# Two tiles of a dense layer's first product in one PSUM bank

## The diff under test

Two neighbouring tiles, f = 2p and 2p + 1, now write the two halves of one 2 KB bank, `pM[p % 2]` in place of `pM[f % 2]`, and the bank is waited for once a pair. Sigmoid, product, high half and low half each take 512 columns at once, in the gap that holds the pair's second tile. `sig` and the `g32` ring grow in columns; the ring holds 2 pairs in place of 4 tiles. The semaphores count pairs (FP = 8 a part).

```diff
-    GR = 4
+    FP = FT1 // 2
+    GR = 2
...
-            sig = ab("sig", [128, 2, TM], F32)
-            g32 = ab("g32", [128, GR, TM], F32)
+            sig = ab("sig", [128, 2, 2 * TM], F32)
+            g32 = ab("g32", [128, GR, 2 * TM], F32)
...
+        def pairs(gap):
+
+            return [f // 2 for f in tiles(gap) if f % 2]
...
                     for f in tiles(gap):
+                        pair, col = divmod(f, 2)
...
-                        if f < 2:
-                            pe.wait_ge(s_x2lo_ready, n * KD + f + 1)
-                        pe.wait_ge(s_g32_ready, n * FT1 + f + 1)
+                        if f in (0, 2):
+                            pe.wait_ge(s_x2lo_ready, n * KD + pair + 1)
+                        if col == 0:
+                            pe.wait_ge(s_g32_ready, n * FP + pair + 1)
...
-                                ins = pe.matmul(pM[(f + part.slot) % 2][:, 0:TM], a, m, start=kd == 0 and i == 0,
-                                                stop=kd == KD - 1 and i == 2)
-                        ins.then_inc(s_l1_done, 1)
+                                ins = pe.matmul(pM[(pair + part.slot) % 2][:, col * TM:(col + 1) * TM], a, m,
+                                                start=kd == 0 and i == 0, stop=kd == KD - 1 and i == 2)
+                        if col:
+                            ins.then_inc(s_l1_done, 1)
...
-            def low_g(part, f):
-                pool.wait_ge(s_ghi_ready, part.n * FT1 + f + 1)
-                nc.gpsimd.tensor_tensor(g_lo[:, f, :], g32[:, f % GR, :], g_hi[:, f, :],
-                                        ALU.subtract).then_inc(s_glo_ready, 1)
+            def low_g(part, pair):
+                pool.wait_ge(s_ghi_ready, part.n * FP + pair + 1)
+                two = slice(2 * pair, 2 * pair + 2)
+                nc.gpsimd.tensor_tensor(g_lo[:, two, :], g32[:, pair % GR, :].rearrange("p (f t) -> p f t", f=2),
+                                        g_hi[:, two, :], ALU.subtract).then_inc(s_glo_ready, 1)
...
-            def high_g(part, f):
-                act.wait_ge(s_g32_ready, part.n * FT1 + f + 3)
-                nc.scalar.activation(g_hi[:, f, :], g32[:, f % GR, :], ACT.Copy).then_inc(s_ghi_ready, 1)
+            def high_g(part, pair):
+                act.wait_ge(s_g32_ready, part.n * FP + pair + 3)
+                nc.scalar.activation(g_hi[:, 2 * pair:2 * pair + 2, :],
+                                     g32[:, pair % GR, :].rearrange("p (f t) -> p f t", f=2),
+                                     ACT.Copy).then_inc(s_ghi_ready, 1)
...
-                    for f in tiles(s):
-                        act.wait_ge(s_l1_done, n * FT1 + f + 1)
-                        nc.scalar.activation(sig[:, f % 2, :], pM[(f + part.slot) % 2][:, 0:TM], ACT.Sigmoid,
+                    for pair in pairs(s):
+                        act.wait_ge(s_l1_done, n * FP + pair + 1)
+                        nc.scalar.activation(sig[:, pair % 2, :], pM[(pair + part.slot) % 2][:, :], ACT.Sigmoid,
                                              scale=1.0 / (SA * SWI)).then_inc(s_sig_ready, 1)
-                        if f:
-                            high_g(part, f - 1)
+                        if pair:
+                            high_g(part, pair - 1)
...
-                for f in tiles(s)[which]:
-                    dve.wait_ge(s_sig_ready, part.n * FT1 + f + 1)
-                    dve.wait_ge(s_glo_ready, part.n * FT1 + f + 1)
-                    nc.vector.scalar_tensor_tensor(out=g32[:, f % GR, :], in0=pM[(f + part.slot) % 2][:, 0:TM],
-                                                   scalar=SG / (SA * SWI), in1=sig[:, f % 2, :],
+                for pair in pairs(s)[which]:
+                    dve.wait_ge(s_sig_ready, part.n * FP + pair + 1)
+                    dve.wait_ge(s_glo_ready, part.n * FP + pair + 1)
+                    nc.vector.scalar_tensor_tensor(out=g32[:, pair % GR, :], in0=pM[(pair + part.slot) % 2][:, :],
+                                                   scalar=SG / (SA * SWI), in1=sig[:, pair % 2, :],
                                                    op0=ALU.mult, op1=ALU.mult).then_inc(s_g32_ready, 1)
```

More of the change, by code:

```diff
@@ L727, in mlp @@
                         if m_ < 2 and f == 0:
-                            pe.wait_ge(s_g32_ready, (n + 1) * FT1 + m_ + 1)
+                            pe.wait_ge(s_g32_ready, (n + 1) * FP + m_ + 1)
                         if m_ == 0:
-                            pe.wait_ge(s_glo_ready, n * FT1 + f + GR + 1)
+                            pe.wait_ge(s_glo_ready, n * FP + f // 2 + GR + 1)
                         if m_ == 2 and f == 0:
@@ L980, in mlp @@
                 if not part.second:
-                    for f in tiles(s):
-                        if f:
-                            low_g(part, f - 1)
+                    for pair in pairs(s):
+                        if pair:
+                            low_g(part, pair - 1)
                 elif s == 0:
-                    low_g(part, FT1 - 1)
+                    low_g(part, FP - 1)
             def low_weights(i, lev):
@@ L1186, in mlp @@
                 if not part.second:
-                    for f in tiles(s):
-                        act.wait_ge(s_l1_done, n * FT1 + f + 1)
-                        nc.scalar.activation(sig[:, f % 2, :], pM[(f + part.slot) % 2][:, 0:TM], ACT.Sigmoid,
+                    for pair in pairs(s):
+                        act.wait_ge(s_l1_done, n * FP + pair + 1)
+                        nc.scalar.activation(sig[:, pair % 2, :], pM[(pair + part.slot) % 2][:, :], ACT.Sigmoid,
                                              scale=1.0 / (SA * SWI)).then_inc(s_sig_ready, 1)
-                        if f:
-                            high_g(part, f - 1)
+                        if pair:
+                            high_g(part, pair - 1)
                 elif s == 0:
-                    high_g(part, FT1 - 1)
+                    high_g(part, FP - 1)
             def high_outputs(part, s):
```

## The computation

```python
def _moe_ref(x, w_in, w_out) -> np.ndarray:
    h = x @ w_in                          # (3072, 384) @ (384, 2048)
    g = h * (1.0 / (1.0 + np.exp(-h)))
    return (g @ w_out).astype(np.float32)

def reference(**kwargs):
    ...
    attn_out = _attn_ref(**attn_kwargs)
    x = np.ascontiguousarray(attn_out.transpose(0, 2, 1, 3)).reshape(B * S, H * D)
    x = _moe_ref(x=x, **moe_kwargs)
    return _moe2_ref(x=x, **moe2_kwargs)
```

## Baseline

| | |
|---|---|
| time, median of 3 runs | 2201.36 us (2200.58 to 2202.33) |
| the profiled execution's own time | 2201.81 us |
| its span | 2200.1 us |
| TensorE matmul busy | 2113.8 us, 96% |
| VectorE busy | 1584.9 us, 72% |
| ScalarE busy | 1017.7 us, 46% |
| GpSimd busy | 733.9 us, 33% |
| first product's matmuls (L721), first to last start | 115.3 to 761.4 us |

### Its profile

The page is one execution under the profiler, slowest core; times in us unless marked ns, Lnnn a source line. Parts: engine busy times, 40 slices in busy tenths (PEclk is TensorE's granted clock), DMA queues, the critical chain, the costliest instruction groups (busy, mean ns, idle before and its releaser), DMA issues.

```text
span 2200.1 us, 58703 instructions
## 1 busy us (share of the span) xinstructions
PE 2113.8 (96%) x25270; PEld 1600.2 (73%) x25270; DVE 1584.9 (72%) x3303; ACT 1017.7 (46%) x1904; POOL 733.9 (33%) x657
## 2 busy tenths in 40 slices
PE   3689999999999999999999999999999999999999
PEld 3578888888888767776667777766677777666776
DVE  5878787777776367777777777777777777777666
ACT  4666666666665443344433333444333344434333
POOL 8433333333322422353321332332232232232112
PEclk9899999999999999999999999999999999999999
DMA  3211111101100200000000000000000000000000
GB/s 98 83 20 24 24 24 24 24 15 23 24 14 10 87 1 30 1 30 30 1 30 30 1 9 22 30 1 30 30 1 30 30 1 30 30 1 1 30 29 30
DMA packets 92834, 54.21 MB, mean 25 GB/s; under 512 B 75776, under 2 KB 89088, under 8 KB 92192
## 3 DMA queue, kind: packets, MB, share of 16 engines
q1 hardware_dynamic: 88672, 43.95, 7.2%
q10 hardware_dynamic: 3904, 6.50, 0.8%
HBM read 45.72 MB, written 4.72 MB: 23 GB/s over the span
## 4 chain that ended last, share of the span: by engine, by line
PE 82%; DVE 8%; POOL 4%; issue 3%; ACT 2%; DVEq 0%; POOLq 0%
PE pC L822 17%; PE pM L812 15%; PE pA L822 8%; PE pM L735 8%; PE pZ L812 8%; PE pP L812 8%; PE pM L721 4%; PE pX L822 4%; PE pP L543 2%; POOL norm L952 1%; DVE a L1402 1%; DVE ad L1425 1%; PE pC L515 1%; PE pX L566 1%; PE pZ L570 1%
## 5 line engine op out<-in xcount | busy, mean ns | idle before, releaser
L1056 POOL TENSOR_TENSOR mid<-s,mid 128x1024 f16<-128x1024 f32 x144 | 306.5, 2128 | 974.0 <-ACT mid L1296 974.0
L822 PE MATMUL pC<-wop,mid 128*128 128x192 f16 x4608 | 396.5, 246 | 0.0
L812 PE MATMUL pM<-x,wop 128*128 128x512 f16 x1728 | 388.6, 379 | 0.0
L822 PEld LDWEIGHTS pC<-wop,mid 128*128 128x128 f16 x4608 | 381.8, 98 | 0.0
L812 PEld LDWEIGHTS pM<-x,wop 128*128 128x128 f16 x1728 | 168.9, 98 | 203.7
L1285 ACT ACTIVATE h<-pP 128x512 f32<-128x512 f32 x96 | 57.3, 597 | 500.1 <-PE pP L812 500.1
L1296 ACT ACTIVATE mid<-s 128x1024 f16<-128x1024 f32 x192 | 203.0, 1057 | 141.7 <-DVE s L1694 140.0
L721 PE MATMUL pM<-x,mid 128*128 128x256 f16 x1728 | 210.7, 275 | 26.7 <-DVE g L1509 22.1
L973 POOL TENSOR_TENSOR mid<-g,mid 128x256 f16<-128x256 f32 x192 | 142.7, 749 | 263.6 <-ACT mid L1180 262.9
L822 PE MATMUL pA<-wop,mid 128*128 128x192 f16 x2304 | 205.8, 246 | 1.9 <-DVE mid L1672 1.9
L721 PEld LDWEIGHTS pM<-x,mid 128*128 128x128 f16 x1728 | 161.2, 98 | 56.5 <-DVE g L1509 33.1
(11 more groups left out here) (235 smaller groups left out, 3640.9 us busy)
## 6 DMA issues: line engine op xcount, KB each, us to landing
stage<-in_moe_w SPq DMA_DIRECT2D x15, 1536.0 KB, 6.6
x<-in_q SPq DMA_DIRECT2D x24, 192.0 KB, 2.7
v_in<-in_v SPq DMA_DIRECT2D x24, 192.0 KB, 2.7
out<-mid SPq DMA_DIRECT2D x12, 384.0 KB, 2.4
k_in<-in_k SPq DMA_DIRECT2D x23, 192.0 KB, 3.5
x<-in_moe_w_in ACTq DMA_DIRECT2D x1, 3072.0 KB, 11.7
x<-in_moe_w_out ACTq DMA_DIRECT2D x1, 3072.0 KB, 12.6
wop<-in_moe_w SPq DMA_DIRECT2D x1, 1536.0 KB, 10.3
```

The costliest lines, as they stand in the source:

```text
L812: ins = pe.matmul(dst[:, :], a, b, start=kd == 0 and m_ == 0, stop=kd == KD - 1 and m_ == 2)
L822: ins = pe.matmul(bank_[:, i * DH:(i + 1) * DH], a, b, start=start and i == 0 and j == js[0] and m_ == 0, stop=stop and i == 1 and j == js ...
L1056: nc.gpsimd.tensor_tensor(aop[:, 1, S1:, j, :], s32[:, g % 2, :, :], aop[:, 0, S1:, j, :], ALU.subtract).then_inc(s_s_lo, 1)
```

## Expected

TensorE is nearly always busy in the first product, so only its idle time can be won: 22.1 us of waits plus 6 us of longer matmuls, about 28, less 8, gives 20; 2201 - 20 = 2181 us, between 2170 and 2195 us.

## Measured

About level: a run takes 0.25% less time than it did.

The changed kernel took 2196.52 us (median of 15 runs, 2195.54 to 2197.51) against 2202.36 us before (15 runs, 2200.25 to 2203.41). The ratio is 0.9975, 95% interval 0.9967 to 0.9983: faster by a quarter of a per cent, some 5.8 us, where 20 us were forecast. The profiled execution's span is 2194.6 us.

The account below looks back on a forecast made before the run.

Parts of the forecast that it names:

- the waits for `g` would go: Dense layer's first product: TensorE's idle time of 22.1 us in 21 waits for g should go with pairs.
- some 6 us of longer matmuls: First product: a matmul occupies 120.6 ns against 117.1 ns in the second, 6 us more over 1728, lost at the waits' edges.
- VectorE would need less time for the products: VectorE: 96 products instead of 192, 680 ns for 512 columns against twice 417, taking 15 us off its queue.
- some 8 us would be lost to new waits of TensorE for the masks or the right side: First-product stretches: part of the freed time becomes TensorE's waits for masks or right side; some 8 us taken off.
- the root would start about 1 us later: GpSimd, nine stretches: the root starts behind a pair's low half, up to twice 0.74 us, so about 1 us later.
- only the root gates VectorE: VectorE's queue, behind which TensorE caught up, starts with GpSimd's square root of 2.90 us, which starts behind g's low half.
- the ring of two pairs would cost about nothing: Last pair's product waits for the low half two pairs back, but about as long as its own sigmoid takes.

## Review

### Why the prediction was wrong

The forecast was 2181 us, 20 us faster; the measured time is 2196.5 us against 2202.4 us, 5.8 us faster. The direction held and the size did not.

Below, a stretch is the time in which one part's first product runs. There are twelve, times in a stretch count from its first weight load, and the stage reaches from the first of them to the experts. The low half of q, the masks and the masked product are results of VectorE that the attention's matmuls on TensorE need.

**The main cause.** TensorE's stalls in the stretches of the first product were not made by the banks alone. VectorE's queue ran late there, and the wait for `g` was the place where TensorE met it. With two tiles to a bank TensorE no longer waits for `g` (22.1 us to nothing), runs on, and meets the same late queue at its next operands: 12.2 us of waits for the low half of q, 7.2 us for the masked product, 4.4 us for others (all but 0.2 us of these in the last two stretches), 23.8 us in all. So TensorE's idle time in the stage did not shrink (23.3 us before, 24.5 us after); what was won, 7.1 us, is busy time of its matmuls. The number that shows the late queue: with the pairs and their banks and the same instructions, but the square root moved ahead of the low half of g on GpSimd and gap 3's product behind the masks on VectorE, the wait for the low half of q fell from 12.2 to 0.6 us and the stage from 662.6 to 653.0 us. And in the kernel with single tiles the root's move alone took 6.9 us off the stage, with the wait for `g` down from 22.1 to 16.2 us though no bank was touched. For the masked product's 7.2 us this is not shown: neither move made them less.

**Where the banks did count.** In the last stretch TensorE has no attention work left, and the kernel with single tiles stands 3.78 us for `g` in front of its last tile; its granted clock is at half for some 6 us behind that. With pairs, the time from that stretch's start to the experts fell from 47.6 to 44.1 us. These 3.5 us stand beside 3.9 us from the second to the ninth stretch together; the others lost 1.5 us. The forecast does not tell the 3.78 us from the other waits, though the list of waits names it as the longest. What of the 3.5 us is the wait and what the clock was not separated.

Point by point:

- That the waits for `g` would go, and some 6 us of longer matmuls with them: right, 22.1 and 6.6 us, 28.7 us together. That these 6 us lie at the edges of the waits is not so throughout: a stretch without any listed wait had the same 0.5 us of them. About 1 us is the half clock of the last tile, whose nine matmuls took 2.10 us in place of 1.16 us.
- That VectorE would need less time for the products: right. A pair takes 690 ns, two single tiles took 834 ns. The Trainium skill, "VectorE: DVE Perf Modes", section "The TRN2 errata", says that many small tiles pay a fixed time per instruction that a larger tile pays once, and gives (N + 151) / 0.96 ns for a float32 add of N columns: 691 ns for 512, and for 256, by an estimate from its formula, 424 ns. The trace agrees, though this operation also reads PSUM: 690 and 417 ns.
- That some 8 us would be lost to new waits of TensorE for the masks or the right side: this is the step that failed. The mechanism was named and its price was a guess, with no row behind it. It measured 23.8 us. The rows to size it by were in the trace: VectorE began the low half of q 22.7 us into the stretch and was done at 23.3 us, and TensorE began its product with it at 23.4 us. There was no room, so time that TensorE won ahead of that point had to come back as a wait. In the kernel after, both still begin at 22.7 and 23.4 us.
- That the root would start about 1 us later, since the low half of a whole pair stands ahead of it: the direction held, the size was 0.6 us (12.5 against 11.9 us of the stretch). A pair's low half took 1.19 us, not twice 0.74 us.
- That only the root gates VectorE: incomplete. VectorE takes the gap's first product ahead of the masks. For a single tile it stood 1.70 us, and then 1.07 us more for the root. For a pair it stands 2.42 us, until the second tile is there, and then 0.24 us for the root. The two gates end almost together, so neither is worth much alone: the root's move took 3.0 us off the stage, the product's move added 4.4 us to it, both together took 9.6 us off. In this kernel the sigmoid waits for the pair's second tile. The Trainium skill, "PSUM — Partial Sum Buffer", section "PSUM bank collisions raise a hardware error", says that two engines that use one bank in the same 32 partitions at once raise a hardware error, so by that rule a pair's first half can't be read while TensorE writes the second. No run here shows that.
- That the ring of two pairs would cost about nothing: nearly right. With four pairs in it in place of two the stage was 1.7 us shorter.

What stays open is the wait for the masked product, 7.2 us in the changed kernel, 5.5 us with four pairs in the ring, and 8.4 us with both moves, of the root and of gap 3's product. It is the second stall of a stretch, in gap 6; in the kernel with single tiles TensorE stood there 1.12 us for `g`, and the early root left that as it was. In gap 6 VectorE stands 1.07 us for a sigmoid that ScalarE runs behind the copy of the right side, in the changed kernel and with both moves alike. That this is the cause was not tried. Also open is what single tiles would take with both moves: with the root early alone, single tiles and pairs took the same time from the second stretch to the tenth, 459.0 and 459.1 us, so there the change may be worth nothing once VectorE's queue is on time.

### What to carry to other kernels

A wait that a profile puts before one instruction is the place where two engines meet, not the price of what is waited for. Before a change takes it away, look at what the waiting engine needs next and when that is ready, counted from the start of the period: if the next operand comes no earlier than now, the wait moves there. To size such a change, follow the late engine's queue back to where it last stood idle. And look at the longest wait by itself: it may lie in a part of the kernel with other neighbours, where the gain does arrive. There may be two gates that end together, and then either one alone gives little, or even costs.

### What the runs showed of the hardware

On GpSimd a square root by `pow` of 16 columns took 2.93 us, more than a subtraction with 1024 columns (2.13 us), and it stood in the queue ahead of what VectorE waited for. The subtraction took 0.74, 1.19 and 2.13 us for 256, 512 and 1024 columns, so pairing tiles saves 0.29 us of two times 0.74 us there.

In the kernel before, TensorE stood for 3.78 us in front of its last tile of the dense layer's first product (755.96 to 759.74 us). The granted clock, 1.00 until 758 us, was 0.51 from 758 to 760 us and 0.50 from there to 764 us, which is the lower of its two levels (1.2 and 2.4 GHz), and 1.00 again from 766 us. In the changed kernel the longest wait there is 1.40 us, and the clock stayed at 1.00. The length of one wait alone does not decide it: with gap 3's product behind the masks the same wait took 1.41 us, and the clock was 0.50 from 762 to 764 us.
